# Attention, routed experts and a gated product in one kernel: splits block by block, and gate, feature and weight work at other places

## The diff under test

Six edits. They add and remove no arithmetic.

1. POOL's `low_w1` (and `low_first`) and the three-block subtraction of `low_x2_sums` are issued as one instruction for each block instead of one for three or four blocks.
2. In the first half, PE makes the gate's last chunks in two parts, with two products between; `transpose_gate`, `transpose_top` and `spread_top` come later in PE's order; ACT copies the third gate bank before the weights' high parts; ACT takes the exponential one set later, and DVE negates the maximum two instructions earlier.
3. The column sums of the eight rounds move from the tiles 0 to 7 to the tiles 1 to 8.
4. ACT scales `acc` earlier in each set of the second half, in other portions.
5. Ahead of the last layers, DVE makes the features of tile t - 2 before it adds tile t, and splits weight parts in the tiles 1, 2, 6 and 7.
6. In the last layers, the two parts of a unit's low split go into two sets, the second layer's quarters into the sets 0, 1, 6, 7 (1, 2, 6, 7 in the first group), and POOL's second mix for the next group one set later.

```diff
+    def w2_at(g):
+        return (1, 2, 6, 7) if g == 0 else (0, 1, 6, 7)
+    AB_LOW = {2: [(2, 0)], 3: [(2, 1)], 4: [(3, 0)], 5: [(3, 1)]}
+    AB_LOW_FIRST = {3: [(2, 0), (2, 1)], 4: [(3, 0)], 5: [(3, 1)]}
...
POOL:
+        def low_w1(unit, place, i):
+            pool.wait_ge(w1_hi, 2 * unit + i + 1)
+            for block in range(3) if i == 0 else range(3, 7):
+                src = raw[place][:, 1 + block, :, :] if i == 0 else mixed[place][:, block - 3, :, :]
+                ins = pool.tensor_tensor(w1l[place][:, block, :, :], src, w1h[place][:, block, :, :].bitcast(F32),
+                                         ALU.subtract)
+            ins.then_inc(w1_lo, 1)
...
-                pool.tensor_tensor(tl4[:, :, :, token:token + m], sums[:, 0:3, :, :],
-                                   th4[:, :, :, token:token + m].bitcast(F32), ALU.subtract).then_inc(x2_tlo, 1)
+                for i in range(3):
+                    ins = pool.tensor_tensor(tl4[:, i, :, token:token + m], sums[:, i, :, :],
+                                             th4[:, i, :, token:token + m].bitcast(F32), ALU.subtract)
+                ins.then_inc(x2_tlo, 1)
...
-                if n in (5, 6) and g + 1 < GROUPS:
-                    mix_ab(g + 1, n - 5)
+                if n in (5, 7) and g + 1 < GROUPS:
+                    mix_ab(g + 1, (n - 5) // 2)
ACT:
+        copy_gate(2, 1, 0)
         high_first(1)
-        copy_gate(2, 1, 0)
         copy_gate(3, 1, 1)
-        WEIGHED = [(0, 1), (2, 3, 4), (5, 6), (7, 8)]
+        WEIGHED = [(0,), (1, 2), (3, 4), (5, 6)]
...
+                if first and n == 3:
+                    act.wait_ge(top_neg, 1)
+                    act.activation(P[:, :, :], P[:, :, :], ACT.Exp, bias=small[:, 2:3]).then_inc(p_exp, 1)
+                if second:
+                    for tile in WEIGHED[n]:
+                        weigh(tile)
                 high_hidden(i, nth, 2 * h + m, s, 1, 1)
...
-                if first and n == 2:
-                    act.wait_ge(top_neg, 1)
-                    act.activation(P[:, :, :], P[:, :, :], ACT.Exp, bias=small[:, 2:3]).then_inc(p_exp, 1)
-                if second:
-                    for tile in WEIGHED[n]:
-                        weigh(tile)
+            if second:
+                weigh(NT - 2)
+                weigh(NT - 1)
...
-                if n < 4:
-                    high_w2(HALVES + g, HALVES + g + 1, n)
+                if n in w2_at(g):
+                    high_w2(HALVES + g, HALVES + g + 1, w2_at(g).index(n))
DVE:
                 add_c01(i, nth, s, early)
+                if first and n == 2:
+                    less_largest()
                 low_hidden(i, 2 * h + m, s, 0)
...
-                if first and tile < SINKHORN_ROUNDS:
-                    sinkhorn_columns(tile)
-                    if tile < SINKHORN_ROUNDS - 1:
+                if first and tile > 0:
+                    sinkhorn_columns(tile - 1)
+                    if tile < SINKHORN_ROUNDS:
                         sinkhorn_rows()
...
+        for tile in range(NT):
+            if tile >= 2:
+                low_x2(tile - 2)
+            if tile in (1, 2):
+                low_w1(UNITS, 0, tile - 1)
+            if tile in (6, 7):
+                low_w1(UNITS + 1, 1, tile - 6)
             add_tile(E - 1, 1, tile)
-            low_x2(tile - 2)
...
+                for unit, part in lows[0:1]:
+                    low_w1(UNITS + GC * g + unit, unit % 2, part)
                 add_c11(i, n, s)
                 add_u4(i, n, s)
+                for unit, part in lows[1:2]:
+                    low_w1(UNITS + GC * g + unit, unit % 2, part)
                 add_c10(i, n, s)
-                if n < 4:
-                    low_w2(HALVES + g, n)
+                if n in w2_at(g):
+                    low_w2(HALVES + g, w2_at(g).index(n))
PE, half_of_sets, first:
                 make_first(6, 0, t_lo, T_NTH[2, 1, 0])
-                pe.wait_ge(x_lo, 2 * PAIRS)
+                pe.wait_ge(x_lo, 2 * PAIRS - 1)
                 gate(1, 0, range(2, KC))
-                gate(1, 1, range(2, KC))
...
                 make_first(4, 0, gate_copied, 2)
+                pe.wait_ge(x_lo, 2 * PAIRS)
+                gate(1, 1, range(2, KC))
                 make_first(3, 0, gate_copied, 3)
-                transpose_gate()
...
                 make_first(6, 1, gate_copied, 4)
+                transpose_gate()
...
                 make_first(7, 1, u4_done, 1)
-                transpose_top()
...
                 make_first(3, 1, u3_done, 1)
+                transpose_top()
...
-                    if first and (n, p) == (2, 6):
+                    if first and (n, p) == (2, 4):
                         spread_top()
PE, results:
-                if isinstance(e, int) and half == 0 and tile < SINKHORN_ROUNDS:
-                    layer2(half, tile, lambda: sum_columns(tile))
+                if isinstance(e, int) and half == 0 and tile > 0:
+                    layer2(half, tile, lambda: sum_columns(tile - 1))
```

More of the change, by code:

```diff
@@ L658, in low_first @@
         def low_first(unit, i):
[L659 to L670 removed]
+            low_w1(unit, unit, i)
         def low_hidden(i, nth, m, s, b):
@@ L1399, in half_of_sets @@
                     low_w2(2 * e + h, c)
-                if first and n < 3:
-                    (logits, largest, less_largest)[n]()
+                if first and n < 2:
+                    (logits, largest)[n]()
             if first:
@@ L1498, in _ @@
                 i = 8 * E + j
-                unit = {3 if g == 0 else 2: 2, 4: 3}.get(n)
+                lows = (AB_LOW_FIRST if g == 0 else AB_LOW).get(n, [])
                 if j > 0:
```

26 lines of the change are left out of this document (removed).

## What the kernel has to compute

```python
logits = x @ w_gate                     # 1152 x 8
P = np.exp(logits - logits.max())
for _ in range(8):
    P /= P.sum(1, keepdims=True) + 1e-09
    P /= P.sum(0, keepdims=True) + 1e-09
    P *= N / E
for e in range(E):
    out += P[:, e:e + 1] * (np.maximum(x @ w1[e], 0.0) @ w2[e])
```

## Baseline

| | us |
|---|---|
| median of 3 runs (lowest, highest) | 1099.65 (1099.04, 1101.58) |
| the profiled execution | 1099.32 |
| its span in the trace | 1097.5 |
| PE busy (share), weight loads | 1078.8 (98%), 968.5 |
| DVE busy | 713.8 (65%) |
| ACT busy | 420.9 (38%) |
| POOL busy | 337.0 (31%) |
| chain that ended last, by engine | PE 86%, DVE 7%, issue 2%, POOL 2% |

### One profiled run, no edit

The page is one execution under the profiler, slowest core; times in us unless marked ns, Lnnn a source line. Parts: engine busy times, 40 slices in busy tenths (PEclk is TensorE's granted clock), DMA queues, the critical chain, the costliest instruction groups (busy, mean ns, idle before and its releaser), DMA issues.

```text
span 1097.5 us, 19195 instructions
## 1 busy us (share of the span) xinstructions
PE 1078.8 (98%) x6734; PEld 968.5 (88%) x6734; DVE 713.8 (65%) x1502; ACT 420.9 (38%) x975; POOL 337.0 (31%) x424
## 2 busy tenths in 40 slices
PE   9999899999999999999999999999999999999998
PEld 7778779899898989989899898988989889898997
DVE  7778977466664656656566564666647687585672
ACT  6887516252342514325142342514325333032220
POOL 1456614041230413214042240412214265144420
PEclk9999999999999999999999999999999999999999
DMA  9752202111111111111111111111111102121002
GB/s 199 187 128 70 66 13 59 39 39 58 39 57 38 38 51 31 52 57 38 38 38 57 38 57 38 38 57 34 44 58 39 39 4 75 39 63 35 20 1 87
DMA packets 91558, 59.27 MB, mean 54 GB/s; under 512 B 32720, under 2 KB 77776, under 8 KB 91504
## 3 DMA queue, kind: packets, MB, share of 16 engines
q1 hardware_dynamic: 90304, 58.27, 18.9%
q10 hardware_dynamic: 1200, 0.30, 0.1%
HBM read 56.15 MB, written 2.40 MB: 53 GB/s over the span
## 4 chain that ended last, share of the span: by engine, by line
PE 86%; DVE 7%; issue 2%; POOL 2%; ACT 1%; SPq 1%; DMA 0%; DVEq 0%; ACTq 0%
PE bank L1828 14%; PE bank L1830 14%; PE bank L1829 14%; PE bank L1703 12%; PE bank L1705 12%; PE bank L1704 12%; DVE kept_c L1214 3%; PE bank L1651 2%; PE bank L1688 2%; PE bank L1582 1%; POOL kept_c L750 1%; DVE w1l L1266 1%; DVE hl L1491 1%; SPq L486 0%; PE bank L1540 0%
## 5 line engine op out<-in xcount | busy, mean ns | idle before, releaser
L677 POOL TENSOR_TENSOR hl<-kept_c,hh 128x320 fp32r<-128x320 f32 (+1 forms) x128 | 105.2, 822 | 533.7 <-ACT kept_c L872 533.7
L1828 PE MATMUL bank<-w2h,hh 128*128 128x512 f32 x684 | 267.8, 392 | 0.0
L1829 PE MATMUL bank<-w2l,hh 128*128 128x512 f32 x684 | 266.4, 389 | 0.0
L1830 PE MATMUL bank<-w2h,hl 128*128 128x512 f32 x684 | 266.4, 389 | 0.0
L1378 DVE SCALAR_TENSOR_TENSOR acc<-bank,P,acc 128x512 f32<-128x512 f32 x135 | 101.4, 751 | 201.5 <-PE bank L1830 201.4
L1214 DVE TENSOR_TENSOR kept_c<-bank,kept_c 128x256 f32<-128x256 f32 (+1 forms) x440 | 185.1, 454 | 39.6 <-PE bank L1705 36.1
L1703 PE MATMUL bank<-xh,w1h 128*128 128x320 f32 (+1 forms) x704 | 210.0, 298 | 0.2
L1704 PE MATMUL bank<-xl,w1h 128*128 128x320 f32 (+1 forms) x704 | 208.7, 296 | 0.0
L1705 PE MATMUL bank<-xh,w1l 128*128 128x320 f32 (+1 forms) x704 | 208.7, 296 | 0.0
L870 ACT ACTIVATE hh<-kept_c 128x256 fp32r<-128x256 f32 (+1 forms) x256 | 113.8, 445 | 156.7 <-DVE kept_c L1214 156.7
L771 ACT ACTIVATE kept_one<-bank 128x256 f32<-128x256 f32 (+1 forms) x88 | 34.9, 396 | 347.4 <-PE bank L1705 347.4
(11 more groups left out here) (149 smaller groups left out, 1409.8 us busy)
## 6 DMA issues: line engine op xcount, KB each, us to landing
raw<-in_moe_w SPq DMA_DIRECT2D x32, 512.0 KB, 3.6
raw<-in_moe_w SPq DMA_DIRECT2D x32, 256.0 KB, 2.8
raw<-in_moe_w SPq DMA_DIRECT2D x64, 128.0 KB, 2.7
bias<-cum_dram SPq DMA_DIRECT2D x14, 256.0 KB, 3.5
raw<-in_moe_w_a SPq DMA_DIRECT2D x12, 256.0 KB, 2.8
raw<-in_moe_w_b SPq DMA_DIRECT2D x24, 128.0 KB, 2.9
raw<-in_moe_w_out SPq DMA_DIRECT2D x6, 512.0 KB, 4.6
bias_tail<-cum_dram SPq DMA_DIRECT2D x16, 144.0 KB, 4.2
```

The costliest lines, as they stand in the source:

```text
L677: pool.tensor_tensor(hl[:, 3 - place, columns(b, s)], src[:, 0:width(s)], hh[:, place, columns(b, s)].bitcast(F32), ALU.subtract).then_inc ...
L1828: pe.matmul(bank, hh[:, place, at], w2h[:, place, :], start=(nth == 0), stop=False)
L1829: pe.matmul(bank, hh[:, place, at], w2l[:, place, :], start=False, stop=False)
L1830: ins = pe.matmul(bank, hl[:, 3 - place, at], w2h[:, place, :], start=False, stop=(nth == 3))
```

## Forecast, written ahead of the run

Matmuls bound the looped experts and DVE paces PE in the first half, so only PE's waits outside the loop could shrink: 4.05 + 1.6 + 1.8 + 1.0 = 8.45 us off 1099.32, plus 0.33 for the median, rounded 1091.0; range 1087 to 1096.5.

## Measured

New time over old: 0.9899, so faster.

| | before | after |
|---|---|---|
| median of 5 runs each (lowest, highest), us | 1100.41 (1099.04, 1101.58) | 1088.91 (1088.54, 1090.44) |
| the profiled execution, us | 1099.32 | 1088.7 |
| its span, us | 1097.5 | 1086.9 |
| PE busy, us | 1078.8 (98%) | 1074.6 (99%) |
| POOL busy, us (instructions after) | 337.0 | 342.5 (449) |

The ratio after to before is 0.9899, with a 95% interval of 0.9885 to 0.9914: the change makes the kernel 1.0% faster. The forecast of 1091.0 was 2.1 us too high, and its range held the time. The span is 10.6 us shorter, where the sum said 8.45.

What follows compares the result with a forecast made beforehand.

Steps and rivals of the forecast that it cites:

- Price of a wait: PE's timeline: a wait shown as w costs PE about w + 0.26 us.
- Part 6: Last layers: moved splits end five PE waits (3.0 us), new `w2l` waits at three groups cost 2.0; net gain 1.0.
- Part 1: First half: POOL's subtractions block by block shorten DVE's waits; net on DVE 1 to 2.5 us, taken as 1.8.
- Part 2: First half, gate and maximum: five PE waits costing 8.1 us shrink to 4.05; gain 4.05, bounds 1 and 6.5.
- The waits left over: First half: new or remaining PE waits of 0.9 + 0.75 + 0.85 + 0.95 + 0.6 = 4.05 us.
- Part 3: First column sum: a tile now covers the first row scaling, ending PE's wait of 1.48 us; counted within the gate's gain.
- Part 4: Second half: ACT's earlier scalings of `acc` end two PE waits; gain 1.6 us, bounds 0.8 and 1.7.
- Part 5: Start of last layers: features first frees PE at about 886.1 instead of 887.96; gain 1.8 us, bounds 0 and 3.5.
- Rival 1: First half: DVE keeps its pace, waits shorter but more numerous; gate and blocks give 1 us: 1094.1; chance 0.12.
- Rival 2: Last layers: DVE lags in sets 6 and 7, tiles start 1.5 us late; term becomes -2.0: 1094.0; chance 0.10.
- Rival 3: The port isn't what held DVE and PE's order only moves waits; all within 2 us of before; chance 0.07.
- Rival 4: Start of last layers: PE's clock stays low through three sets after close waits, 13 us lost: 1104; chance 0.07.

Runs made afterwards that it cites:

- run 8: Kernel after, with the last layers' final `w2l` quarter moved ahead of additions in set 7 (behind u3, ahead of c11): 1086.71 us.
- run 7: Kernel after, with the splits of the last layers back at their old places: 1090.78 us.
- run 5: Kernel after, with ACT's scalings of `acc` back at their old places: 1091.1 us.
- run 1: Kernel before, with only POOL's low splits and features' subtraction issued block by block: 1098.25 us, ratio 0.9982.
- run 2: Kernel after, with POOL's weight and features' subtractions each in one instruction again: 1090.68 us.
- run 4: Kernel after, with the column sums back in the tiles 0 to 7: 1092.41 us.
- run 6: Kernel after, with DVE's old order ahead of the last layers (addition first, features after, weight splits in one place): 1091.24 us.
- run 12: Kernel before, unchanged, profiled once more to see where the clock falls: 1100.13 us in one execution.
- run 9: Kernel after, with POOL's first product of factors between the blocks of the last tile's features: 1089.44 us.
- run 10: Kernel after, with POOL's weight splits in halves of a block, fourteen instructions for a unit instead of seven: 1091.91 us.
- run 11: Kernel after, with the last `w2l` quarter early in set 7 and the features' subtraction in one POOL instruction again: 1086.04 us, ratio 0.9868.

## Review

### Why the prediction was right, and by how much its steps were off

**What bounds it** holds. The gain is all in PE's waits outside the loop, and the loop's rows are the same.

**Price of a wait.** w + 0.26 was borne out twice: 0.50, 0.50, 0.30 gave 2.2 us for 2.08 (run 8), and the products with a wait of 0.33 take 0.59 more than undisturbed ones (run 7). It counts the shown wait alone. The 1.6 of run 5 is the 1.23 of its wait of 0.97 and a hidden one of the same cause, and in Part 6 such hidden ones were missed.

**Part 1** was right in mechanism and too small. DVE did give some back: 1.10 us on the two `w2l` of the first place, and nothing on the one of the second (1.23 for 1.22), where I counted 0.6 at each. By DVE's own positions nearly all of the gain comes at the second place: in run 1 DVE is 0.8 us ahead where set 2's first `hl` starts, and 2.9 us ahead when it negates the maximum. At the first tile the blocks bring 2.65 us alone, not 1.8.

**Part 2** held in its total and is incomplete in its reasons. "ACT sat 2.70 us for the negated maximum with PE's `keep_one` queued behind. DVE now makes it earlier, and ACT asks for it a set later" is what run 2 shows: by the order alone the wait of 1.56 goes. But run 1 shows that it goes by the blocks alone too, since DVE's `hl` of 2.30, which I had counted in part 1 already, stood ahead of the negation. I had read one link of a chain as its only cause. So the gains of the two parts don't add up wait by wait, and beside the blocks the order brings only 0.6 us at the first tile. That the sum did not fail by this is in part luck: it priced all waits of the first half in one pool, whichever edit took them away.

**The waits left over** were put at 4.05 us; shown there are 0.74, 0.43, 0.75 and 0.16. The first three were forecast at 0.9, 0.75 and 0.85 with the price in them, and are 1.0, 0.69 and 1.01 by the same price. What did not come is the 0.6 for POOL's `hl` ahead of the first tile, and about half of the 0.95 of short waits in set 2 (the 0.16 is 0.42 by price). That is nearly the 1 us by which the first half beat its sum (5.08 for 4.05); 0.16 more is the earlier start.

**Part 3**: gone as forecast. Undone alone it costs 2.6 us (run 4), more than the 1.74 in the sum, since the first tile comes earlier beside the order of the gate and DVE's first row scaling does not.

**Part 4**: 1.6 forecast, 1.62 measured, 1.6 in run 5.

**Part 5**: 1.8 forecast, 2.09 at the chain's end. Its three terms can be told apart there: the blocks cost 0.56 (run 1; 0.54 in run 2) where 0.35 was forecast, the `w2l` that left this set gives 0.44 (run 7) for 0.4, and the order of the features gives 2.21 (13.75 in run 6 for 11.54) for 1.9; 2.21 + 0.44 - 0.56 = 2.09. The first two belong to edits 1 and 6. Counted from the first product of the last layers (874.33 before, 867.63 after), the sums for tile 7 start at 0.70 instead of 2.91, and the last sum for tile 8 at 5.52 instead of 7.73: 2.2 us earlier, where 1.9 was forecast. The new order of waits (0.21, 0.95, 1.31 for forecast 0.5, 0.9, 1.9) was nearly met. The clock's fall costs nothing under this chain, as said: 13.63 with it, and 14.19 without it in run 1, less the 0.54 that the three blocks cost where no fall is near (run 2 beside the kernel after): 13.65.

**Part 6**: mis-sized, 1.0 forecast and 1.8 measured behind the chain. The cost side was nearly right, 2.0 forecast and 2.2 measured (run 8). So the gain side was too small, 3.0 forecast and 3.9 measured. The five waits gave 0.49 each and not 0.59. What was missing is the lateness of the products beside them, too small to show as a wait (run 7). The hidden wait just ahead of the shown one did stay, as forecast: in set 5 of group 0 that product takes 1.06 us with and without the edit.

**The rivals.** Rival 1 (the blocks let POOL in between and DVE keeps its pace) is refuted by run 1. Rival 2 is refuted: the waits at the tiles are 0.50 at most. Rival 3 is refuted by runs 1 and 2. Rival 4 did not come: the mean granted clock of the profiled execution after was 1.000, and the two slowest executions lost 1.5 us and not 13. That 2.36 alone did not lower the clock is true of the first trace only; in run 12 the clock fell at the end of a wait of 2.37.

### What to carry to other kernels

Where VectorE sets the pace with instructions that have two SBUF operands, look for those that last several times their usual time beside a long GpSimd instruction, and cut the long one; follow a wait back over all engines, and undo each edit by itself, since one wait can have two sufficient remedies whose gains don't add. Cut only as far as GpSimd has slack: seven pieces for two gained 1.5 to 2.65 us, fourteen lost some 1.6 again, and on a chain that ends on GpSimd one piece was the best. When a wait is taken away, look at how far apart the starts around it are, not at the shown wait alone. Of the work that a stage's entry waits for, nothing should stand last in its engine's queue before that entry: moving one instruction of 0.68 us ahead was worth 2.2 us in three stages, while taking away a wait in the middle of a stretch that another engine's whole work sets was worth nothing (run 9).

### What the runs showed of the hardware that was not expected

**The granted clock falls at places that differ between executions of the same kernel, and comes back within a few microseconds.** Busy time by stretch shows it, the number before the DMA share being the granted clock; first the kernel before, then run 1, which has the same two waits:

```profile
876.00:884.00 8.00, 5.99 (x34) 5.61 (x35) 5.88 (x18) 4.12 (x10) 4.44 (x5) 0.79 0.01 2
```

```profile
873.00:881.00 8.00, 5.39 (x40) 4.63 (x39) 5.89 (x18) 3.12 (x8) 4.51 (x8) 1.00 0.01 2
```

Both falls of run 12, that of run 2 (after waits of 1.78 and 0.74) and the second of run 10 (after 1.97) began within 1 us of a wait's end, before or after; another in run 10 lay at 10.6 us, in attention. But the waits 1.09 and 0.92 brought no fall in runs 1 and 6, and 2.36 none in the first trace. So most falls traced here stand beside waits of this size, and such waits don't settle it; what does is open. In the five executions of the kernel after, the mean granted clock was 1.000 in three (1088.54 to 1088.91) and 0.998 in two (1090.11, 1090.44). All 28 executions of the kernel before that were timed beside the runs had 0.997 or 0.998, and the four of run 11 had 1.000. My estimate for a fall at full cost is thus 1.5 us, about the 16 matmuls at 0.21 instead of 0.12. It may be that fewer waits bring fewer falls and that this is a part of the gain; it was not shown, and in the two traces compared above it is not needed, since their stretches account for the whole 10.60 us and the fall before hides under the chain.

**VectorE and GpSimd hold each other for whole instructions.** With one instruction on POOL, DVE's 0.41 became 2.55; with four, POOL's 2.9 of undisturbed blocks (0.72 each) became 4.08 while two `w2l` that took 1.28 together before took 2.38. The rule of the Trainium skill (GPSIMD Engine Reference, section 8), that the SBUF interfaces are shared with VectorE's instructions of two SBUF inputs, agrees with all of it. Each piece also has a price of its own: 768 columns take 1.85 in one piece and 2.13 in three, 0.14 for each start added. The same page, section 3.1, says that each GpSimd instruction passes two software dispatch hops where VectorE has one, and gives no time for them; the traces agree that a start costs something.
